# Second feed-forward block with seven Strassen products per feature chunk, in token blocks of 512 and 640

### What is the reference?

```python
def _moe_ref(x, w_in, w_out, alpha):          # d_ff 2048
    h = x @ w_in
    g = np.maximum(h, 0.0) + alpha * np.minimum(h, 0.0)
    return g @ w_out

def _moe2_ref(x, w_a, w_b, w_out):            # d_model 512, d_ff 1536
    a = x @ w_a
    b = x @ w_b
    return (a * b @ w_out)
```

### What was edited?

The two products `a` and `b` of a feature chunk, for a block of tokens, are taken as one 2 x 2 block matrix product: the rows of the left side are the chunk's columns of `w_a` and of `w_b`, the inner dimension is halved (features 0 to 255 and 256 to 511), and the block's tokens are halved. Strassen's seven products then stand in place of eight. A unit is one chunk with one token block (512 tokens as 2 x 256, or 640 as 2 x 320), so there are 24 units. The operands' sums are made by GpSimd for each chunk (`sums_of_q`), those of the tokens once. In a unit, seven products go into four PSUM banks (Y, Z, X, W); ScalarE copies three of them out on the way (`keep_products`), GpSimd forms two differences, and VectorE six steps (`mix`), the last ones being the products of `a` and `b`. The output product of two chunks goes into one of two PSUM banks for each tile of 128 tokens and is added up in SBUF by VectorE (`add_out`), in the places that `O_AFTER` gives. The weights `w_a` and `w_b` are loaded by chunk, three buffers in turn, and so is `w_out`, four buffers in turn. The input arrays `w_a` and `w_b` are laid out by chunk. The diff, cut to its core:

```diff
--- before.py
+++ after.py
-SPLIT_AT = B * WHOLE * P
-N2 = 384
-TILES2 = N2 // P
-PASSES2 = TOKENS // N2
+N_OF = (256, 320)
+COL_OF = (0, 2 * N_OF[0])
...
+GROUPS = FC2 // 2
+CROSSED = [(0, 0), (1, 0), (0, 1), (1, 1)]
+PLAIN = [(0, 0), (0, 1), (1, 0), (1, 1)]
+UNITS = [(2 * g + f, cb) for g in range(GROUPS) for f, cb in (CROSSED if g in (0, GROUPS - 1) else PLAIN)]
+M_ORDER = (3, 2, 1, 5, 4, 6, 7)
+Q_SLOT = {1: 0, 3: 1, 4: 2, 6: 3, 7: 4, 2: 5, 5: 6}
+SUM_ORDER = ((2, 1, 5, 6, 7), (5, 2, 1, 6, 7))
+PART_ORDER = ((3, 2, 1, 5, 4, 6, 7), (3, 5, 2, 1, 4, 6, 7))
+RAWS, WOS = 3, 4
+Q_AT = {1: [2], 3: [3], 5: [4], 7: [5], 9: [6], 11: [7], 13: [8], 15: [9], 17: [10], 19: [11]}
+O_AFTER = {3: [(0, 0), (0, 1), (0, 2), (0, 3)], 4: [(0, 4), (0, 5)], 5: [(0, 6), (0, 7)], 6: [(0, 8)]}
+for _g in range(1, GROUPS - 1):
+    O_AFTER |= {4 * _g + 3: [(_g, 0), (_g, 1)], 4 * _g + 4: [(_g, 2), (_g, 3), (_g, 4)],
+                4 * _g + 5: [(_g, 5), (_g, 6)], 4 * _g + 6: [(_g, 7), (_g, 8)]}
+O_AFTER[4 * GROUPS - 1] = [(GROUPS - 1, _t) for _t in range(TILES)]
...
+        def banks(u):
+
+            return {name: (4 * u + n) % 6 for n, name in enumerate("YZXW")}
...
+            def sums_of_q(f):
+                pool.wait_ge(raw_in[f % RAWS], 16 * (f // RAWS + 1))
+                if f < 2:
+                    pool.wait_ge(u_full, up_use(LAST_SEQ) + 1)
+                else:
+                    pool.wait_ge(product_done, 7 * unit_of(f - 2, 1) + 7)
+                for m in (1, 3, 4, 6, 7):
+                    one, two, sign = w_terms(f, m)
+                    last = nc.gpsimd.tensor_tensor(q_sum[:, f % 2, Q_SLOT[m], :, :], one, two, sign)
+                last.then_inc(q_summed, 1)
+
+            def differences(u):
+                n = N_OF[UNITS[u][1]]
+                s1, s2, s3 = (m_sb[:, u % 2, m, 0:n] for m in range(3))
+                pool.wait_ge(kept_out, 3 * u + 2)
+                nc.gpsimd.tensor_tensor(s3, s3, s2, ALU.subtract).then_inc(differed, 1)
+                pool.wait_ge(kept_out, 3 * u + 3)
+                pool.wait_ge(differed, 2 * u + 1)
+                nc.gpsimd.tensor_tensor(s1, s1, s3, ALU.add).then_inc(differed, 1)
+
+            def lo_of_g2(u):
+                f, cb = UNITS[u]
+                pool.wait_ge(g2hi_done, u + 1)
+                here = (slice(None), f // 2 % 2, f % 2, cols_of(u))
+                nc.gpsimd.tensor_tensor(g2_lo[here], g_f[:, u % 2, 0:2 * N_OF[cb]], g2_hi[here].bitcast(f32),
+                                        ALU.subtract).then_inc(g2lo_done, 1)
+
+            pool.wait_ge(yT_out, 4)
+            for m in SUM_ORDER[0]:
+                sum_of_y(m)
+            sums_of_q(0)
+            sums_of_q(1)
+            for u in range(len(UNITS)):
+                differences(u)
+                if u:
+                    lo_of_g2(u - 1)
+                for f in Q_AT.get(u - 1, []):
+                    sums_of_q(f)
+            lo_of_g2(len(UNITS) - 1)
...
+            def hi_of_q(f):
+                act.wait_ge(q_summed, f + 1)
+                nc.scalar.activation(q_hi[:, f % 2, 0:5, :, :], q_sum[:, f % 2, 0:5, :, :], ACT.Copy)
+                nc.scalar.activation(q_hi[:, f % 2, 5, :, :], w_pure(f, 2), ACT.Copy)
+                nc.scalar.activation(q_hi[:, f % 2, 6, :, :], w_pure(f, 5), ACT.Copy).then_inc(qhi_done, 1)
...
+            def keep_products(u):
+                n = N_OF[UNITS[u][1]]
+                for at, (name, place) in enumerate((("Y", 2), ("Z", 1), ("X", 0))):
+                    act.wait_ge(product_done, 7 * u + at + 1)
+                    if u >= 2:
+                        act.wait_ge(mixed, 6 * (u - 2) + 6)
+                        act.wait_ge(differed, 2 * (u - 2) + 2)
+                    nc.scalar.activation(m_sb[:, u % 2, place, 0:n], ps[:, banks(u)[name], 0:n],
+                                         ACT.Copy).then_inc(kept_out, 1)
+
+            def hi_of_g2(u):
+                f, cb = UNITS[u]
+                act.wait_ge(mixed, 6 * u + 6)
+                if f >= 4:
+                    act.wait_ge(o_full, TILES * (f // 2 - 1))
+                nc.scalar.activation(g2_hi[:, f // 2 % 2, f % 2, cols_of(u)], g_f[:, u % 2, 0:2 * N_OF[cb]],
+                                     ACT.Copy).then_inc(g2hi_done, 1)
 
             halves_of_h(LAST_UP)
             evict_x_turn(TILES - 1)
             parts_of_g(LAST_UP)
...
+            evict_y(TILES - 2)
+            parts_of_g(LAST_UP + 1)
+            evict_yT(0)
+            evict_yT(1)
+            parts_of_g(LAST_UP + 2)
+            evict_yT(2)
+            evict_yT(3)
+            hi_of_y(0, 3)
+            parts_of_g(LAST_UP + 3)
+            hi_of_y(0, 2)
+            hi_of_y(0, 1)
+            evict_yT(4)
+            evict_yT(5)
+            hi_of_y(0, 5)
+            hi_of_y(0, 4)
+            evict_yT(6)
+            parts_of_g(LAST_SEQ)
+            evict_yT(7)
+            hi_of_y(0, 6)
+            hi_of_y(0, 7)
+            act.wait_ge(u_full, up_use(LAST_SEQ) + 1)
+            hi_of_y(1, 3)
+            hi_of_q(0)
             evict_y(TILES - 1)
...
+            hi_of_y(1, 5)
+            hi_of_q(1)
+            keep_products(0)
+            evict_yT(8)
+            for m in (2, 1, 4):
+                hi_of_y(1, m)
+            hi_of_wo(0)
+            for u in range(1, len(UNITS)):
+                keep_products(u)
+                hi_of_g2(u - 1)
+                if u == 1:
+                    hi_of_y(1, 6)
+                    hi_of_y(1, 7)
+                for f in Q_AT.get(u - 1, []):
+                    hi_of_q(f)
+                if u % 2 and u // 2 + 1 < FC2:
+                    hi_of_wo(u // 2 + 1)
+            hi_of_g2(len(UNITS) - 1)
...
+            def lo_of_q(f):
+                dve.wait_ge(qhi_done, f + 1)
+                nc.vector.tensor_tensor(q_lo[:, f % 2, 0:5, :, :], q_sum[:, f % 2, 0:5, :, :],
+                                        q_hi[:, f % 2, 0:5, :, :].bitcast(f32), ALU.subtract)
+                nc.vector.tensor_tensor(q_lo[:, f % 2, 5, :, :], w_pure(f, 2), q_hi[:, f % 2, 5, :, :].bitcast(f32),
+                                        ALU.subtract)
+                nc.vector.tensor_tensor(q_lo[:, f % 2, 6, :, :], w_pure(f, 5), q_hi[:, f % 2, 6, :, :].bitcast(f32),
+                                        ALU.subtract).then_inc(qlo_done, 1)
...
+            def mix(u):
+                n = N_OF[UNITS[u][1]]
+                bank = banks(u)
+                y_out, z_out, x_out, w_out_ = (ps[:, bank[name], 0:n] for name in "YZXW")
+                c11, c22 = m_sb[:, u % 2, 0, 0:n], m_sb[:, u % 2, 2, 0:n]
+                dve.wait_ge(product_done, 7 * u + 5)
+                dve.wait_ge(differed, 2 * u + 2)
+                nc.vector.tensor_tensor(c11, z_out, c11, ALU.add).then_inc(mixed, 1)
+                dve.wait_ge(mixed, 6 * u + 1)
+                nc.vector.tensor_tensor(c11, c11, y_out, ALU.subtract).then_inc(mixed, 1)
+                dve.wait_ge(product_done, 7 * u + 6)
+                nc.vector.tensor_tensor(c22, x_out, c22, ALU.add).then_inc(mixed, 1)
+                dve.wait_ge(mixed, 6 * u + 3)
+                if u >= 2:
+                    dve.wait_ge(g2lo_done, u - 1)
+                nc.vector.tensor_tensor(g_f[:, u % 2, n:2 * n], z_out, c22, ALU.mult).then_inc(mixed, 1)
+                dve.wait_ge(product_done, 7 * u + 7)
+                nc.vector.tensor_tensor(c11, w_out_, c11, ALU.add).then_inc(mixed, 1)
+                dve.wait_ge(mixed, 6 * u + 5)
+                nc.vector.tensor_tensor(g_f[:, u % 2, 0:n], y_out, c11, ALU.mult).then_inc(mixed, 1)
+
+            def add_out(g, t):
+                n = O_ORDER.index((g, t))
+                dve.wait_ge(o_full, n + 1)
+                if g == 0:
+                    nc.vector.tensor_copy(o_sb[:, t, :], ps[:, GT + n % 2, :]).then_inc(o_added, 1)
+                else:
+                    dve.wait_ge(o_added, TILES * (g - 1) + t + 1)
+                    nc.vector.tensor_tensor(o_sb[:, t, :], ps[:, GT + n % 2, :], o_sb[:, t, :], ALU.add)\
+                      .then_inc(o_added, 1)
...
+            slope_and_sum(LAST_SEQ)
+            lo_of_y(0, 5)
+            lo_of_y(0, 4)
+            lo_of_g(LAST_SEQ)
+            lo_of_y(0, 6)
+            lo_of_y(0, 7)
+            lo_of_y(1, 3)
+            sum_of_y(5)
+            lo_of_q(0)
+            lo_of_y(1, 5)
+            lo_of_q(1)
+            sum_of_y(2)
+            sum_of_y(1)
+            mix(0)
+            lo_of_y(1, 2)
+            lo_of_y(1, 1)
+            lo_of_y(1, 4)
+            sum_of_y(6)
+            sum_of_y(7)
+            lo_of_wo(0)
+            for u in range(1, len(UNITS)):
+                mix(u)
+                if u == 1:
+                    lo_of_y(1, 6)
+                    lo_of_y(1, 7)
+                for f in Q_AT.get(u - 1, []):
+                    lo_of_q(f)
+                if u % 2 and u // 2 + 1 < FC2:
+                    lo_of_wo(u // 2 + 1)
+                for g, t in O_AFTER.get(u, []):
```

(162 more changed lines are left out.)

241 lines of the change are left out of this document (105 added, 136 removed).

### Where does the old version spend its time?

One profiled execution on the slowest core, in us unless ns is written; L12 is line 12 of the kernel. 1 busy time (PEld: TensorE's weight loads), 2 busy tenths in 40 slices (PEclk: granted clock), 3 DMA queues, 4 the chain that ended last, 5 costly groups with the idle time before them and its releaser, 6 DMA issues.

```text
span 642.1 us, 10897 instructions
## 1 busy us (share of the span) xinstructions
PE 609.4 (95%) x4188; PEld 509.2 (79%) x4188; DVE 424.3 (66%) x848; ACT 350.3 (55%) x630; POOL 286.3 (45%) x281
## 2 busy tenths in 40 slices
PE   8686679999998999999998999999999999999998
PEld 6564566776786888888877878899999999999997
DVE  6999999999999999999999006664322122212111
ACT  3799586776886778777776644543322112121112
POOL 0337679659999887789968760000000000000000
PEclk9898699999998999999999999999999999999999
DMA  8999291342222432133340442820011000010001
GB/s 278 359 380 380 100 333 49 100 150 86 60 56 81 134 108 82 59 86 124 116 132 21 142 142 83 295 98 1 1 50 50 0 1 1 0 50 1 1 1 49
DMA packets 30930, 68.06 MB, mean 106 GB/s; under 512 B 2720, under 2 KB 7328, under 8 KB 30752
## 3 DMA queue, kind: packets, MB, share of 16 engines
q1 hardware_dynamic: 30736, 67.32, 30.7%
q10 hardware_dynamic: 144, 0.07, 0.0%
HBM read 53.22 MB, written 14.16 MB: 105 GB/s over the span
## 4 chain that ended last, share of the span: by engine, by line
DVE 51%; PE 44%; issue 3%; POOL 1%; ACT 0%
DVE top L840 26%; DVE work L848 24%; PE ps L1224 8%; PE ps L1222 8%; PE ps L1223 8%; PE ps L1236 4%; PE ps L1237 4%; PE ps L1235 4%; PE ps L1093 1%; PE ps L1054 1%; PE ps L1056 1%; PE ps L1095 1%; PE ps L1055 1%; PE ps L1094 1%; DVE top L864 1%
## 5 line engine op out<-in xcount | busy, mean ns | idle before, releaser
L840 DVE MAX8 top<-work 128x8 f32<-128x576 f32 x210 | 147.7, 743 | 0.0
L937 DVE TENSOR_TENSOR ab<-ps,a_sb 128x384 f32<-128x384 f32 x36 | 20.1, 557 | 134.3 <-PE ps L1224 134.3
L461 POOL TENSOR_TENSOR p_sb<-s_sb,p_sb 128x576 f32<-128x576 f32 x72 | 101.1, 1427 | 15.2 <-ACT p_sb L594 15.2
L848 DVE MATCH_REPLACE8 work<-top,work 128x576 f32<-128x576 f32 x140 | 102.7, 739 | 0.0
L1222 PE MATMUL ps<-y_parts,wab 128*128 128x384 f32 x288 | 97.2, 338 | 0.0
L1224 PE MATMUL ps<-y_parts,wab 128*128 128x384 f32 x288 | 96.6, 336 | 0.0
L1223 PE MATMUL ps<-y_parts,wab 128*128 128x384 f32 x288 | 96.4, 335 | 0.0
L594 ACT ACTIVATE p_sb<-s_sb,kth_big 128x576 f32<-128x576 f32 x72 | 55.6, 787 | 14.3 <-POOL neg_max L456 14.3
L1054 PE MATMUL ps<-win_hi,xT_parts 128*128 128x512 f32 x144 | 59.5, 413 | 3.8 <-issue 2.5
L809 ACT ACTIVATE ab_hi<-ab 128x384 fp32r<-128x384 f32 x36 | 18.9, 525 | 77.9 <-DVE ab L937 77.9
L600 ACT ACTIVATE p_sb<-p_sb,neg_max 128x576 f32<-128x576 f32 x72 | 55.9, 776 | 9.2 <-POOL p_sb L461 9.1
(11 more groups left out here) (108 smaller groups left out, 1396.3 us busy)
## 6 DMA issues: line engine op xcount, KB each, us to landing
v_sb<-in_v SPq DMA_DIRECT2D x36, 320.0 KB, 3.0
s_dram<-keep_sb SPq DMA_DIRECT2D x16, 576.0 KB, 6.1
s_sb<-s_dram SPq DMA_DIRECT2D x16, 576.0 KB, 3.8
k_sb<-in_kT SPq DMA_DIRECT2D x23, 288.0 KB, 3.3
win_raw<-in_w_in SPq DMA_DIRECT2D x4, 1024.0 KB, 8.5
wout_raw<-in_w_out SPq DMA_DIRECT2D x4, 1024.0 KB, 8.8
wab_raw<-in_w_a SPq DMA_DIRECT2D x8, 384.0 KB, 4.1
wab_raw<-in_w_b SPq DMA_DIRECT2D x8, 384.0 KB, 6.3
```

What stands on the lines that cost most here:

```text
L461: nc.gpsimd.tensor_tensor(p_sb[:, chain.par, c, :], s_sb[:, chain.slot, c, :], p_sb[:, chain.par, c, :], ALU.subtract).then_inc(masked, 1)
L840: largest = nc.vector.max(top32[:, pair.par, c, 8 * r:8 * r + 8], work[:, c, :] if r else s_sb[:, pair.slot, c, :])
L848: nc.vector.match_replace(work[:, c, :], top32[:, pair.par, c, 8 * r:8 * r + 8], work[:, c, :] if r else s_sb[:, pair.slot, c, :], -3.0e38)\
```

### How fast was the old version?

| | us |
|---|---|
| measured time, median of 3 runs (644.25 to 644.53) | 644.3 |
| span of the profiled execution | 642.1 |
| TensorE busy in it | 609.4 |
| VectorE busy | 424.3 |
| ScalarE busy | 350.3 |
| GpSimd busy | 286.3 |
| TensorE busy from 400 to 600 us | 199.8 |
| VectorE, ScalarE, GpSimd busy from 400 to 600 us | 59.4, 55.4, 0.0 |
| granted TensorE clock from 400 to 600 us, share of full speed | 1.00 |

### What was predicted before the run?

The prediction took the second block, from 411 us on, to be bound by TensorE. Its terms summed as 644.3 - 18 - 2 + 22 + 5 + 11 = 662 us, with a range of 642 to 675 us.

### Faster or slower?

Change in run time: +11.4%.

The changed kernel takes 718.0 us (median of 4 runs, 717.0 to 718.3) where the kernel before takes 644.3 us: 1.114 times as long (95% interval 1.113 to 1.115), 73.8 us more.

What follows compares the result with a forecast made beforehand.

Steps and rivals of the forecast that it cites:

- Seven products for eight save 18 us: Second block's input matmuls: 864 of 384 columns become 504 of 256 and 504 of 320, 150 to 132 us.
- The last output tiles no longer wait, 2 us less: Last group's outputs: no more waiting for one last product and its parts, about 2 us less.
- Four stalls of the third output tile, 22 us: After units 8, 12, 16 and 20: third tile waits for the first one's addition, 5 to 6 us each.
- ScalarE held by the sums, five times 1 us: Kept products of other units: delayed about 1 us, five times, by ScalarE held by GpSimd's sums, 5 us.
- The start, 11 us: Operands of two token blocks and first two chunks' sums: about 4 us before unit 0, 7 up to unit 4.
- strongest way to the other side: Second block: early sums never hold VectorE, stalls vanish, half the start cost stays, 630 us; chance of faster 0.18.

Runs made afterwards that it cites:

- A last step: Against the 641.05 us version, ScalarE keeps the second unit's products and VectorE mixes that unit before two operands of the other token block are made: 640.97 us.
- The best: Against the first rearranged start: first unit's products kept and mixed earlier, three token sums on GpSimd, two additions ahead of low parts behind unit 3: 641.05 us (0.995).

### Why the time rose by 74 us where 18 were forecast

The main cause of the slowdown is waits of TensorE behind in-order queues, 65.8 us in a block that had none, and a clock that fell in them, which made the matmuls behind them some 20 us longer. The largest part is a load that was issued too late: with only SyncE's order of loads changed, the kernel took 685.9 instead of 718.0 us. Next come output additions that VectorE did behind other work: with only its order changed, 689.0 us. With both, 660.1 us, and with GpSimd's sums made earlier too, 647.1 us, against 644.3 us before the change. All the added work is still in that kernel. Below, a unit is one feature chunk with one of two token blocks; there are 24, numbered from 0.

Point by point, as the forecast had it (644.3 - 18 - 2 + 22 + 5 + 11 = 662 us):

- **Seven products for eight save 18 us.** Right in kind, a little large. 864 matmuls at 0.173 us, 150 us, became 504 at 0.120 and 504 at 0.147 us, 134.6 us: 15 us less. The extrapolated pace of 0.116 us at 256 columns was 0.120. Where no wait is left, the gain is there: two chunks take 34.7 us (from 489.56 to 524.28 us in the version with all orders changed and the first rearranged start), against 37.4 us before at the paces of its rows (72 matmuls of 384 columns for each chunk and 27 of 512: 2 x (72 x 0.173 + 27 x 0.232)).
- **The last output tiles no longer wait, 2 us less.** Wrong, worth nothing: TensorE was not idle at the end of the kernel before either, and both kernels end 3.6 us behind the start of their last matmul (638.54 to 642.1, 712.74 to 716.3 us).
- **Four stalls of the third output tile, 22 us.** The forecast: output tiles share two PSUM banks, so the third waits until VectorE has added up the first, and VectorE makes the next chunk's low parts before that. Right in place, cause and size: 22.1 us in four waits, 5.5 us each. With one addition ahead of the low parts they are all gone.
- **ScalarE held by the sums, five times 1 us.** This is the step that failed. The mechanism was seen: ScalarE stands at the next chunk's high parts, which wait for GpSimd's sums, and the copies out of PSUM behind them, which TensorE needs, come late. But its size was taken from the durations on GpSimd, as if the weights were there. They were not. SyncE, which issues the loads, works in order too: the load of `w_out` for chunk 6 (`load_wo`), which waits for 18 output tiles, stood ahead of the load of `w_a` and `w_b` for the same chunk (`load_raw`), and so it was for chunks 4, 8 and 10. Four gaps of 7.1 to 8.9 us came of it, 31.7 us instead of 5. With the loads reordered, these four gaps fell to 3.1 us (1.8 us and three of 0.4 us). That remainder is about what the forecast priced: it had the work right and the queue missing.
- **The start, 11 us.** Right for the waits: 4.8 us before unit 0, 3.7 us for mixing and 3.3 us in unit 3 make 11.8 us. But the block starts 7.6 us later than before (418.3 against 410.7 us) where 4 were forecast: beside the 4.8 us, transposes of later tokens are now done ahead of it, and TensorE waits 1.2 us for VectorE in the block before (0.2 us in the kernel before). Rearranging the start gave 3.2 us, and moving some sums to GpSimd with the other steps a further 2.8 us. A last step only moved the wait.
- **The clock: no term at all.** The sum had every matmul at the full clock. In the gaps TensorE idled, and the matmuls behind them ran at half speed: three of 512 columns lie 0.43 us apart where 0.23 is the pace. The rows of the third output tile behind unit 8 show the wait and the slow pace; the granted clock is 1.00 from 506.5 to 509.5 us, 0.55 from 515.0 to 518.5 us, and 1.00 again from 518.5 to 521.0 us:

```profile
509.17 0.39 PE L1431 MATMUL ps<-wo_hi,g_lo 128*128 128x512 f32 x1
...
515.09 0.79 PE L1429 MATMUL ps<-wo_hi,g_hi 128*128 128x512 f32 x1 [5.54 <-DVE o_sb L1075]
515.68 0.63 PE L1430 MATMUL ps<-wo_lo,g_hi 128*128 128x512 f32 x1
516.11 0.63 PE L1431 MATMUL ps<-wo_hi,g_lo 128*128 128x512 f32 x1
516.53 0.63 PE L1429 MATMUL ps<-wo_hi,g_hi 128*128 128x512 f32 x1
```

  Adding up what each matmul of the block takes beyond the full-clock pace of its shape (0.120, 0.147, 0.173, 0.230 us for 256, 320, 384 and 512 columns), with the waits and the transposes left out, gives 24.0 us after and 2.1 us before: 21.9 us. Of it, 1.9 us are the last matmul ahead of each wait on its way through the array; some 20 us are the slow pace. That this is the clock is shown by filling eight of the gaps with 336 dummy matmuls: the granted clock from 500 to 650 us rose from 0.88 to 1.00, the same sum fell from 24.0 to 8.2 us, and the time from 718.0 to 706.4 us. The Trainium skill, "TensorE: Matmul & The Clock Gate", section "What's actually happening", says that the clock is throttled by default and that activity releases the throttle; its two levels are 1.2 and 2.4 GHz. The trace agrees: behind the gap ahead of 515.09 us the granted clock is near half (0.55, most of the stretch at the lower level) and then full again, and the pace at 512 columns goes from 0.23 to 0.43 us and, at the next output tiles (524.14 us), back to 0.23.

The sum closes. Of the 56 us between 662 and 718, the late loads are 26.7 us (31.7 less 5) and the slower pace 21.9 us; 3 us and 2 us were counted as gains too many, the block starts 3.6 us later than the 4 us that were forecast, and 1.5 us come back because most transposes are no longer in it: 55.7 us.

The forecast's strongest way to the other side, no stalls and half the start cost for 630 us, was not reached by any order tried. The best stood at 641.05 us, 0.5% under the kernel before (0.9935 to 0.9966). What is left stands at the start: 6 us of waits and a clock of 0.90 from 410 to 460 us. The clock alone is not the bound there: dummy matmuls ahead of the first unit raised it from 0.79 to 1.00 from 416 to 424 us, and the kernel took 640.85 us. VectorE is busy for 18.2 of the 20 us from 416 to 436 us, but no run took work off it.

### What carries over to other kernels?

A wait that sits in a queue belongs to everything behind it: for each engine, the queue that issues loads included, go through its order and ask what the next item waits for and who needs the item after that. When a kernel saves work on the bounding engine by giving more to the others, price each chain from the load on, and price each gap twice, once for the idle time and once for the slow clock after it (here 61 us of gaps inside the block brought some 20 us). Before giving such a change up, move the blocking items; here four changes of order, with no work removed, took 718 us to 644 us.

### What did the runs show of the hardware?

VectorE and GpSimd hold each other up when both work on operands in SBUF. The same low part of 256 columns, with both operands in SBUF, took 1.10 us while GpSimd worked (its operations ran from 493.60 to 495.13 and from 495.27 us on) and 0.41 us while GpSimd was idle:

```profile
494.31 1.10 DVE L1037 TENSOR_TENSOR q_lo<-w_raw,q_hi 128x256 fp32r<-128x256 f32 x1
```

```profile
513.68 0.41 DVE L1037 TENSOR_TENSOR q_lo<-w_raw,q_hi 128x256 fp32r<-128x256 f32 x1
```

The times fit an operation that stands until the other engine's is over, and not one that runs slower throughout: this one ended at 495.41 us, 0.28 us after GpSimd's. GpSimd's own operation there (a difference of 320 columns, 493.60 us) took 1.53 us, where the same one took 0.88 us at 520.45 us with VectorE idle, and it began while VectorE was at low parts of 1,280 columns. The second one, from 495.27 us on, began ahead of VectorE's next low part and took 0.87 us; VectorE's took 1.08 us. That the engine that comes later is the one that stands is a reading of these rows, which no run here tests.

Operations of VectorE with one operand in PSUM did not stretch: the first mixing step of 320 columns took 0.49 us at 522.58 us, while GpSimd ran. The Trainium skill, "GPSIMD Engine Reference", section "Key points", says that GpSimd shares its SBUF interfaces with VectorE, with contention for instructions with two SBUF inputs; this trace agrees. No run here isolates how much of the start's cost it makes.
